# Rounding an expert's weights on ScalarE instead of GpSimd, in the last attention tiles

**Trace summary.** How to read it: one execution, slowest core, us unless ns; L and a number is a source line. 1 busy time by engine, 2 the same in 40 slices (tenths; PEclk the granted TensorE clock), 3 DMA queues, 4 the chain that set the end, 5 groups by cost and what they waited for, 6 DMA issues and landing times.

```text
span 608.1 us, 9679 instructions
## 1 busy us (share of the span) xinstructions
PE 580.0 (95%) x3060; PEld 493.9 (81%) x3061; DVE 304.4 (50%) x719; ACT 245.0 (40%) x546; POOL 97.5 (16%) x142
## 2 busy tenths in 40 slices
PE   5898999889799999999999999999999999999995
PEld 4798899788678888888888888888888888888884
DVE  7566678867746326432364343544344544333431
ACT  4666666522254226222333333443333434333321
POOL 5530500981211111111000000002000002000002
PEclk9999999889999999999999999999999999999998
DMA  9795337411564511351143333235333235333201
GB/s 258 170 253 148 86 113 259 163 58 8 166 217 168 194 36 52 104 194 48 36 138 105 103 104 91 67 102 174 104 105 86 86 88 169 108 103 93 80 1 70
DMA packets 100175, 71.54 MB, mean 118 GB/s; under 512 B 36144, under 2 KB 85296, under 8 KB 100144
## 3 DMA queue, kind: packets, MB, share of 16 engines
q1 hardware_dynamic: 96880, 60.59, 33.8%
q0 software_dynamic: 3264, 10.56, 5.1%
HBM read 61.31 MB, written 9.82 MB: 117 GB/s over the span
## 4 chain that ended last, share of the span: by engine, by line
PE 85%; DVE 8%; ACT 3%; issue 1%; DMA 1%; POOL 0%; POOLq 0%; SPq 0%; DVEq 0%; ACTq 0%
PE bank L1291 11%; PE bank L1293 11%; PE bank L1292 11%; PE bank L1302 5%; PE bank L1304 5%; PE bank L1303 5%; PE bank L1001 4%; PE bank L1207 4%; PE bank L1209 3%; PE bank L1208 3%; PE bank L1186 3%; PE bank L1188 3%; PE bank L1187 3%; PE bank L1009 2%; PE bank L1195 1%; PE bank L1036 1%
## 5 line engine op out<-in xcount | busy, mean ns | idle before, releaser
L1729 DVE TENSOR_TENSOR hid<-bank,sig 128x512 f32<-128x512 f32 x36 | 24.9, 692 | 137.9 <-PE bank L1293 137.9
L762 ACT ACTIVATE probs<-probs,neg_max 128x184 f32<-128x184 f32 x96 | 42.2, 440 | 39.4 <-DVE neg_max L1414 39.0
L723 POOL DMA_INDIRECT out_dram<-o_sb,out_idx x12 | 11.7, 976 | 287.0 <-ACT o_sb L729 284.2
L1291 PE MATMUL bank<-x_hi,w_hi_g 128*128 128x512 f32 x144 | 56.6, 393 | 0.0
L1293 PE MATMUL bank<-x_hi,w_lo_g 128*128 128x512 f32 x144 | 56.1, 390 | 0.0
L1304 PE MATMUL bank<-w_hi_o,hid_lo 128*128 128x512 f32 x144 | 56.1, 390 | 0.0
L1291 PE MATMUL bank<-x_hi,w_hi_v 128*128 128x512 f32 x144 | 56.1, 390 | 0.0
L1292 PE MATMUL bank<-x_lo,w_hi_g 128*128 128x512 f32 x144 | 56.1, 390 | 0.0
L1292 PE MATMUL bank<-x_lo,w_hi_v 128*128 128x512 f32 x144 | 56.1, 390 | 0.0
L1302 PE MATMUL bank<-w_hi_o,hid_hi 128*128 128x512 f32 x144 | 56.1, 390 | 0.0
L1303 PE MATMUL bank<-w_lo_o,hid_hi 128*128 128x512 f32 x144 | 56.1, 390 | 0.0
(11 more groups left out here) (259 smaller groups left out, 1224.7 us busy)
## 6 DMA issues: line engine op xcount, KB each, us to landing
stage_g<-in_moe_w_gate_dram SPq DMA_DIRECT2D x36, 256.0 KB, 3.1
stage_v<-in_moe_w_val_dram SPq DMA_DIRECT2D x36, 256.0 KB, 3.6
stage_o<-in_moe_w_out_dram SPq DMA_DIRECT2D x36, 256.0 KB, 2.6
w_raw<-in_moe_w_dram SPq DMA_DIRECT2D x4, 1024.0 KB, 6.1
w_raw<-in_moe_w_dram SPq DMA_DIRECT2D x2, 2048.0 KB, 11.5
y_tokens<-y_cur POOLq DMA_DIRECT2D x13, 256.0 KB, 2.3
q_in<-in_q_dram SPq DMA_DIRECT2D x12, 256.0 KB, 3.1
k_raw<-in_k_dram SPq DMA_DIRECT2D x16, 192.0 KB, 3.6
```

Source lines behind the costliest of these rows:

```text
L1291: pe.matmul(bank[w][:, :], w_hi[u][w][:, cols], x2_hi[:, tg, kk, :], start=(kk == 0), stop=False)
```

**Timings so far.**

| what | value |
|---|---|
| median of 3 runs | 611.39 us |
| the profiled execution's own time / its span | 609.7 us / 608.1 us |
| busy: PE, DVE, ACT, POOL | 580.0, 304.4, 245.0, 97.5 us |
| the star's weights, issue to landing | 6.5, 8.4 and 13.5 us, issued at 98.3 to 99.4 us |
| a gather of a peeled block, issue to landing | 3.5 us |
| VectorE scales tile 8, 9, 10, 11 (L1434), start | 104.94, 116.74, 127.22, 134.28 us |
| VectorE copies the first gathered block, start | 127.83 us |

**Reference program.**

```python
scores_all = np.concatenate([scores_l_m, scores_s], axis=-1)
a = np.exp(scores_all - np.max(scores_all, axis=-1, keepdims=True))
a = a / (np.sum(a, axis=-1, keepdims=True) + 1e-09)
x = np.matmul(a, v_all)                    # (2, 8, 768, 64) -> 1536 tokens x 512
...
e_idx = np.argmax(x @ w_gate, axis=1)      # one of 8 experts for each token
for e in range(E):
    mask = e_idx == e
    h = np.maximum(x[mask] @ w1[e], 0.0)   # w1[e] 512 x 1024
    out[mask] = gate_w[mask, None] * eom[mask, e, None] * (h @ w2[e])   # w2[e] 1024 x 512
...
gate = 1.0 / (1.0 + np.exp(-(x @ w_gate)))  # 512 x 1536
return gate * (x @ w_val) @ w_out
```

**Modification.** ScalarE makes w_hi of the star, piece i in the quarter 39 + i of the attention (quarter 4n + c for tile n, c = 1 to 4), behind that quarter's exponentials: two pieces in tile 9, four in tile 10, two in tile 11. GpSimd waits for each piece and takes the difference as before. The order of GpSimd's work, the loads and the gathers stay as they are.

```diff
             def split_star_w1(kk):
 
-                pool.wait_ge(w1_loaded[kk // 2], 16)
-                pool.tensor_copy(w1_hi[:, kk, :], w1_land[:, kk, :]).then_inc(w1_hi_ready, 1)
                 pool.wait_ge(w1_hi_ready, kk + 1)
                 pool.tensor_tensor(w1_lo[:, kk, :], w1_land[:, kk, :], w1_hi[:, kk, :].bitcast(F32), ALU.subtract)\
                     .then_inc(w1_split, 1)
...
             def split_star_w2(kk):
 
                 rows = slice(2 * kk, 2 * kk + 2)
-                pool.wait_ge(w2_loaded, 16)
-                pool.tensor_copy(w2_hi[:, 0, rows, :], w2_land[:, rows, :]).then_inc(w2_hi_ready, 1)
                 pool.wait_ge(w2_hi_ready, kk + 1)
...
+            def round_star(i):
+
+                if i < KD:
+                    act.wait_ge(w1_loaded[i // 2], 16)
+                    copy(w1_hi[:, i, :], w1_land[:, i, :]).then_inc(w1_hi_ready, 1)
+                else:
+                    rows = slice(2 * (i - KD), 2 * (i - KD) + 2)
+                    act.wait_ge(w2_loaded, 16)
+                    copy(w2_hi[:, 0, rows, :], w2_land[:, rows, :]).then_inc(w2_hi_ready, 1)
...
                     if c in units:
                         kt_copy(HP + units[c] // 2, units[c] % 2)
+                    if 4 * n + c >= 4 * (TB + 3) + 3 and 4 * n + c < 4 * (TB + 3) + 3 + KD + KF // 2:
+                        round_star(4 * n + c - 4 * (TB + 3) - 3)
```

**After the run.** The edit cost 0.70% of the run time.

The changed kernel took 614.13 us, the median of 20 runs (612.10 to 616.26), beside 609.70 us for the kernel before (20 runs, 608.27 to 613.57). The ratio is 1.0070, with a 95% interval of 1.0057 to 1.0082: 4.4 us slower by the medians. The profiled execution of the changed kernel took 615.13 us, 1.0 us more than its median.

The account below looks back on a forecast made before the run. No engine was taken as full: TensorE, VectorE and ScalarE formed a ring, VectorE held up by GpSimd, with TensorE the bound behind it. Gain 4.0 - 1.6 = 2.4 us; 611.4 - 2.4 = 609.0 us, range 606.0 to 611.6.

Parts of the forecast that it names:

- GpSimd's work holds VectorE up; without the casts this gets less: Attention tiles, 104.9 to 136.4 us: VectorE's small SBUF operations seem to wait for GpSimd, which loses eight casts of 1.04 us.
- The two hold-ups that were named: VectorE's waits at 106.55 us (1.7 us) and beside the cast at 115.24 us (0.8 us), both expected to go.
- no engine is full here: From 104.9 to 136.4 us no engine is full; TensorE, VectorE and ScalarE run as a ring, with VectorE held up.
- Gross gain 4.0 us: Attention tiles: 1.7 and 0.8 us from two VectorE hold-ups, 1.5 us from shorter TensorE pauses and other hold-ups beside casts.
- ScalarE has room for the eight copies, charged at nothing: Attention quarters: ScalarE idles 1 to 3 us in most, so eight copies of 0.98 us each were charged nothing.
- The late gather costs 1.6 us: First gather, behind GpSimd's fourth difference: issued near 122, landing at 125.5; VectorE wants it near 124 and stalls 1.6 us.
- the way to no gain: The late gather's copy also falls behind a running difference, up to 2.36 us more; within 0.3% had chance 0.39.
- At the worst all is given back: 611.4 us: Late gather's copy held up by a difference, later differences holding up the last tile's scaling: no gain, 611.4 us.

**Why the prediction missed the sign.**

The prediction was 609.0 us, 2.4 us faster than 611.4, and it gave a slower kernel a chance of 0.06; the kernel became 0.7% slower, 614.13 beside 609.70 us. The main cause of the measured outcome is that the first gather of peeled tokens went out 18.75 us behind the scaling of tile 8 instead of 13.92. It stands in GpSimd's order behind four differences; the first three of them now waited for a copy of ScalarE, and the third and fourth ran back to back behind the third copy. VectorE waited 3.31 us for the tokens, copied them in 2.00 us instead of 0.42 because a difference ran beside it, and TensorE, which stood still for 4.73 us meanwhile, came back at the lower of its two clock levels.

- **GpSimd's work holds VectorE up; without the casts this gets less.** This held in tile 9. The two hold-ups that were named fell from 1.85 to 0.17 and from 1.01 to 0.15 us. The forecast began from the reading that no engine is full here; in tile 9 VectorE was, busy for 11.49 of 11.80 us with the hold-ups counted, and this fell to 8.12 us. The Trainium skill, "SBUF — State Buffer", section "Who interferes with whom", calls the port pair that VectorE and GpSimd share an exclusive lock, held for a whole instruction; copy, cast and tensor_scalar can take it, operations of one input outside the two-port modes do not. The trace agrees: a tensor_scalar on 128x8 elements (start 124.59 us, after the change) took 1.50 us and ended with the difference beside it, while a reciprocal on 128x8 (start 116.50 us, before the change) took 0.20 us inside a difference that ran from 116.32 to 118.68.
- **Gross gain 4.0 us.** Tiles 9 and 10 gained 3.40 us together (1.73 + 1.67), so the size was nearly right. That the casts are its cause is not shown. In tile 10 VectorE's busy time did not fall (7.37 and 7.63 us), and what changed there was TensorE's granted clock, 0.84 before and 1.00 after. With all casts left on GpSimd and only the gather moved back, behind the second piece of w2, tiles 9 and 10 took 10.51 and 9.07 us, against 11.80 and 10.48 before and 10.07 and 8.81 after. So 2.7 of the 3.4 us came without the change, in one profile each; in tile 9 even the order of GpSimd's pieces was that of the kernel before, only begun 1.8 us ahead of the scaling of tile 8 instead of with it (one hold-up of 0.8 us so fell ahead of that scaling), and tile 10 again had a clock of 1.00. A part of this gain may therefore be luck.
- **ScalarE has room for the eight copies, charged at nothing.** Right for the attention tiles, where TensorE, VectorE and ScalarE hand each quarter on: tiles 9 and 10 got shorter with five of the copies inside, and with all eight on ScalarE, but the gather earlier and no difference beside the copy of its tokens, the kernel ran at 0.9978 of the time before. That ScalarE's place in the quarter sets the pace of GpSimd was seen, and a little undersized: the first difference began 7.1 us behind the scaling of tile 8, where 6.1 was forecast and 1.1 was the time before. And the rounding on ScalarE is no gain in every order: with the gather ahead of all of GpSimd's pieces, the kernel took 616.16 us with the rounding on ScalarE and 614.65 us with it on GpSimd.
- **The late gather costs 1.6 us.** This is the step that failed: the late arrival took 6.4 us in tile 11 and the stretch behind it (5.19 + 1.18). Three things were mis-sized or left out. First, the time of the gather: by the prediction's own terms two differences behind a fourth piece that is ready at 118.5 us end at 118.5 + 2 x 2.36 = 123.2 us and not near 122, so the landing would be at 126.7 and the stall 2.7 us. Counted from the scaling of tile 8 the gather went out 1.7 us later than the forecast 122, and it took 4.1 us to land instead of 3.5; the wait was 3.31 us. Second, the hold-up of the copy behind the gather, 1.58 us, was named only as the way to no gain. Third, the clock was not charged at all. In tile 11 and the stretch behind it TensorE was idle for 4.3 us more than before and busy for 2.0 us more on the same matmuls. The Trainium skill, "TensorE: Matmul & The Clock Gate", Part 1, has two clock levels, 1.2 and 2.4 GHz, the lower after idling; the trace agrees, with matmuls of 512 columns 0.43 us apart behind the pause and 0.23 us apart from 141.3 us on.
- **At the worst all is given back: 611.4 us.** That counter-case had two pieces, the held-up copy and a hold-up ahead of the last tile's scaling, and stopped at break-even. The first came, 1.58 us. The second came too (a tensor_scalar of 1.78 us, 1.05 before), but TensorE was busy without a gap at that time, so it did not lengthen the chain. What carried the loss past break-even was the longer wait and the slow matmuls.

What shows the cause (ratios are to the kernel before): with the gather put late in the kernel before, and nothing moved to ScalarE, the ratio was 1.0069 (1.0044 to 1.0094), the loss of the changed kernel. With the changed kernel's gather moved into an idle gap of GpSimd, behind the second difference, the time from the scaling of tile 8 to the first result of the peeled expert fell from 53.46 to 50.65 us and the ratio from 1.0070 to 1.0042 (1.0014 to 1.0069), which overlaps the interval of the changed kernel (1.0057 to 1.0082). With the differences also kept away from the copy it fell to 48.01 us, 2.4 below the kernel before, and the ratio to 0.9978 (0.9961 to 0.9995), below both kernels. The early place alone is no cure: with the gather ahead of all differences VectorE waited for no DMA, but was held up for 2.35 and 4.96 us at two other places, and the ratio was 1.0098.

What stays open: the five stretches explain 3.1 us. The two profiled executions differ by 5.4 us, and the rest is the arrival at tile 8, 2.5 us later in that of the changed kernel; the medians differ by 4.4 us. As the other kernels spread from 105.7 to 107.7 us at this point, one profile each cannot say whether any of it belongs to the change. The 2.0 us for the lower clock are read from the busy times of one profile each, and no run changed the clock alone.

**What to carry to other kernels.**

Before work is moved from one engine to another, look at what stands behind it in the first engine's order: a short issue of a DMA behind four pieces inherits every wait that the pieces get. Where VectorE is on the critical path, count not the busy time that GpSimd gives up but where the remaining long GpSimd instructions fall beside VectorE's operations between SBUF tiles, since each can cost a whole instruction. A late arrival in front of TensorE is to be charged with the pause and with the slow matmuls behind it, here 4.3 and 2.0 us.

**What the runs showed of the hardware that had not been expected.**

A VectorE operation can be held up over more than one GpSimd instruction. With the gather moved behind the second difference, a tensor_scalar on 128x8 elements that started at 132.24 us, 0.41 us into a pair of differences back to back (131.83 to 136.52 us), took 4.31 us and ended with the pair. With the gather ahead of all differences another took 4.96 us, over the end of a gather's issue and two differences. A copy of 128x512 in the same two kernels came through between two differences (1.69 and 1.70 us), so which of them wins there is open.
